# First MLP of a fused attention and two-MLP kernel: the order of up and down products at the ends of token blocks

**Profile.** One profiled execution on the slowest core, in us unless ns is written; L12 is line 12 of the kernel. 1 busy time (PEld: TensorE's weight loads), 2 busy tenths in 40 slices (PEclk: granted clock), 3 DMA queues, 4 the chain that ended last, 5 costly groups with the idle time before them and its releaser, 6 DMA issues.

```text
span 639.9 us, 10348 instructions
## 1 busy us (share of the span) xinstructions
PE 627.6 (98%) x3300; PEld 534.2 (83%) x3300; DVE 463.0 (72%) x796; ACT 349.3 (55%) x698; POOL 448.8 (70%) x519
## 2 busy tenths in 40 slices
PE   7999999999999999999999999999999999999998
PEld 4599999999999988888878888788888888888876
DVE  3799999999999976565545766754665678778660
ACT  2689999999989964333334433343332244452341
POOL 3698889898898785777767777756676876867000
PEclk9999999999999999999999999999999999999999
DMA  8946464464644612333232332333230000000001
GB/s 305 304 131 158 104 158 129 127 155 115 169 115 92 220 34 67 87 88 94 95 95 98 99 99 98 98 98 98 88 95 15 1 1 17 34 22 13 35 34 49
DMA packets 26136, 62.94 MB, mean 98 GB/s; under 512 B 3696, under 2 KB 9840, under 8 KB 26096
## 3 DMA queue, kind: packets, MB, share of 16 engines
q1 hardware_dynamic: 24368, 59.30, 32.1%
q10 hardware_dynamic: 1728, 3.15, 1.3%
HBM read 46.51 MB, written 4.72 MB: 80 GB/s over the span
## 4 chain that ended last, share of the span: by engine, by line
PE 56%; POOL 20%; issue 12%; DVE 6%; DMA 2%; ACT 2%; SPq 1%; POOLq 0%; ACTq 0%; DVEq 0%
PE banks L588 11%; PE banks L573 9%; POOL upl L1426 7%; POOL downl L1437 6%; PE banks L556 4%; PE banks L560 4%; POOL downh L1435 3%; PE banks L603 3%; PE banks L604 3%; PE banks L605 3%; DMA pair_t<-k_t 2%; PE banks L748 2%; PE banks L746 2%; PE banks L747 2%; PE banks L618 2%
## 5 line engine op out<-in xcount | busy, mean ns | idle before, releaser
L1453 POOL TENSOR_SCALAR probs<-probs,row_inv 128x768 f32<-128x768 f32 x96 | 87.1, 908 | 26.0 <-DVE row_inv L1076 25.4
L1082 DVE TENSOR_TENSOR probs_tl<-banks,probs_th 128x384 fp32r<-128x384 f32 x192 | 97.3, 547 | 7.0 <-ACT probs_th L863 5.5
L863 ACT CAST probs_th<-banks 128x384 fp32r<-128x384 f32 x192 | 82.7, 482 | 19.3 <-PE banks L573 16.8
L1062 DVE TENSOR_REDUCE neg_max<-banks 128x1 f32<-128x768 f32 x96 | 90.8, 946 | 1.6 <-PE banks L560 1.6
L852 ACT ACTIVATE probs<-banks,neg_max 128x768 f32<-128x768 f32 x96 | 88.1, 918 | 2.5 <-DVE neg_max L1062 2.3
L1056 DVE TENSOR_TENSOR gl<-gate,gh 128x512 fp32r<-128x512 f32 x48 | 41.5, 865 | 61.9 <-ACT gh L837 61.9
L573 PE MATMUL banks<-ident,probs 128*128 128x128 f32 x576 | 78.6, 272 | 0.0
L1437 POOL TENSOR_TENSOR downl<-gelu_raw,downh 128x512 fp32r<-128x512 f32 x48 | 75.5, 1572 | 4.0
L1426 POOL TENSOR_TENSOR upl<-gelu_raw,uph 128x512 fp32r<-128x512 f32 x48 | 71.0, 1480 | 7.1 <-ACT uph L825 6.8
L618 PE MATMUL banks<-gh,downh 128*128 128x512 f32 x192 | 74.9, 390 | 0.6 <-POOL downl L1437 0.6
L603 PE MATMUL banks<-xh,uph 128*128 (+1 forms) x192 | 74.9, 390 | 0.0
(11 more groups left out here) (168 smaller groups left out, 1387.0 us busy)
## 6 DMA issues: line engine op xcount, KB each, us to landing
gelu_raw<-w_gelu SPq DMA_DIRECT2D x48, 512.0 KB, 3.5
ln_raw<-w_ln SPq DMA_DIRECT2D x8, 512.0 KB, 4.2
pair_t<-q_t SPq DMA_DIRECT2D x4, 768.0 KB, 9.1
pair_t<-k_t SPq DMA_DIRECT2D x4, 768.0 KB, 11.6
v_raw<-v_r SPq DMA_DIRECT2D x16, 192.0 KB, 2.4
out<-gelu_raw ACTq DMA_DIRECT2D x12, 256.0 KB, 2.0
kq_raw<-k_t SPq DMA_DIRECT2D x14, 192.0 KB, 3.4
kq_raw<-q_t SPq DMA_DIRECT2D x14, 192.0 KB, 3.5
```

The lines of the kernel that those rows point to most:

```text
L1062: nc.vector.tensor_reduce(out=neg_max[:, col], in_=scores[n % 2], op=ALU.max, axis=mybir.AxisListType.XY, negate=True).then_inc(max_done, 1)
L1082: nc.vector.tensor_tensor(probs_tl[half % 2][at], pt_bank(n, c).rearrange("p (t s) -> p t s", t=CH), probs_th[half % 2][at].bitcast(F32), ...
L1453: nc.gpsimd.tensor_scalar(tile, tile, row_inv[:, n % NP:n % NP + 1], 1.0, ALU.mult, ALU.mult).then_inc(norm_done, 1)
```

**Starting point.**

- median of 3 runs: 642.77 us (642.07 to 643.94)
- profiled execution: its own time, its span: 641.6 us, 639.9 us
- TensorE matmul, busy: 627.6 us (98%)
- TensorE weight load, VectorE, ScalarE, GpSimd, busy: 83%, 72%, 55%, 70%
- granted clock of TensorE, mean: 1.00
- ScalarE, copy of a gate to gh (L837), mean: 621 ns
- chain that ended last, by engine: PE 56%, POOL 20%, issue 12%, DVE 6%

**Computes.**

```python
def _moe_ref(x, w_in, w_out):          # x 1536 x 512, w_in 512 x 2048, w_out 2048 x 512
    h = x @ w_in
    g = h * (1.0 / (1.0 + np.exp(-1.702 * h)))
    return (g @ w_out).astype(np.float32)

def reference(**kwargs):
    ...
    x = attn_out.transpose(0, 2, 1, 3).reshape(1536, 512)
    x = _moe_ref(x=x, ...)
    return _moe2_ref(x=x, ...)         # 512 -> 1024, softmax gate, layer norm, 1024 -> 512
```

**Change tried.** TensorE's last two down products of a block are placed between the next block's first up products, so that up and down alternate there as inside a block. ScalarE's copies of a block's sums, which came before the next block's first two gates, come after them.

```diff
-            def block_head(bl):
+            def block_turn(bl):
 
                 pe.wait_ge(xl_done, (bl + 1) * H)
                 up(bl, 0, 0)
+                down(bl - 1, FF // 2 - 1, 0)
                 up(bl, 0, 1)
+                down(bl - 1, FF // 2 - 1, 1, end=True)
...
             attention_turn(ITS, HEAD_LAG + AHEAD + 3, drain=True)
-            with pe.Fori(0, NBL - 1) as bl:
+            block_body(0)
+            with pe.Fori(1, NBL) as bl:
+                block_turn(bl)
                 block_body(bl)
-                block_tail(bl)
-                block_head(bl + 1)
-            block_body(NBL - 1)
...
             for at in range(1, NBL * PER):
                 if at == PER + 1:
                     act.wait_ge(ln_loaded, ITS * 16)
-                if at % PER == 0:
-                    x2_high(at // PER - 1)
                 for u in range(2):
                     gelu(at, u)
...
+                if at % PER == 0:
+                    x2_high(at // PER - 1)
```

**After the run.** The edit hardly moved the run time (-0.34%).

| | before | after |
|---|---|---|
| median of 19 runs each | 642.57 us (641.42 to 644.04) | 640.22 us (639.51 to 643.18) |
| profiled execution: its own time, its span | 641.6, 639.9 us | 640.41, 638.7 us |
| matmuls of the first MLP, first start to last start | 232.80 to 511.24: 278.44 us | 233.10 to 510.02: 276.92 us |
| chain that ended last: PE, POOL | 56%, 20% | 81%, 4% |

The ratio of the times is 0.9966 (95% interval 0.9958 to 0.9975), that is 2.2 us less, between 1.6 and 2.7 us. In the trace the first MLP got shorter by 1.52 us. (Its first two up products run among the last work of the attention, from 232.80 us on, and its last product follows behind some products of the second MLP; the stretch between, from about 248 us, is what the changed order bears on.)

The account below looks back on a forecast made before the run. TensorE was taken to bound the kernel, a matmul about every 0.23 us in the first MLP. Two ends x 0.52 = 1.0 us plus perhaps 0.2 from hiccups: 642.8 - 1.2 = 641.6 us, range 640.3 to 643.3.

Parts of the forecast that it names:

- within 0.3%: Whole kernel: time within 0.3% of before the change, chance 0.70; faster by over 0.3% had 0.20, slower 0.10.
- The wait for down weights: First MLP, two block ends: second of two successive down products waits for GpSimd's split; 0.42 + 0.10 = 0.52 us each, should vanish.
- The hiccup at the third up product: First MLP, 332.08 to 332.41: 0.10 us lost where the block loop turns; expected to move, not to go.
- the hiccups: First MLP, block ends: small late steps of TensorE, perhaps 0.2 us gained from them in the sum.
- The feared other side: Inner loop's end meets block loop's turn, TensorE's instructions late: 1 to 2 us at two or three places, 645 us; slower 0.10.
- ScalarE's side: After the last down product: gate copy 0.62 us, four sums 2.07 us; first out at 1.3 us, wanted at 2.7; fits.

**Why the prediction was right in direction and mechanism, and too small.**

The forecast was 641.6 us, 1.2 us less, with the most likely case "within 0.3%" (0.70). The kernel took 640.22 us, 0.34% less (interval 0.25 to 0.42%). That is a shade below the lower end of the range, 640.3; from the 642.77 us at which the forecast began, the measured ratio of 0.9966 gives 640.6 us, a shade inside. The direction and one of the two waits were foreseen; that the time came out near the range's edge is owed to the other wait, to the loop, and to a part that stays open.

**Main cause.** At the end of a block TensorE ran three down products and then three up products in a row, and the last of each three asked for its weights before GpSimd had split them: the low part of the last down weights, and the low part of the third up weights. The alternating order gives each of GpSimd's splits its usual time, and the first MLP went from 278.44 to 276.92 us. With the same old order put into the middle of blocks, at three and at six places, the kernel took 1.7 and 3.3 us longer than with none, some 0.56 us a place. At eight of these nine places TensorE first waited for GpSimd's down weights, at one for VectorE's gl, the low part of the gate: what the order takes away is the time for any operand of the product.

**The wait for down weights was the right mechanism, and its size nearly right.** The sum had 0.52 us at each end for it. With the other wait removed alone, by putting ScalarE's cast of the next up weights ahead of the tanh, 0.57 and 0.60 us were left at the two ends. The forecast spoke of two down products in a row; it is three. With the order up, down, down, up, in which only two follow each other, this wait did not come back (that kernel took 640.80 us). The alternative, that it is something of the block's end itself, fell for the greater part: the wait appears in mid-block too.

**The hiccup at the third up product was read wrongly; this step failed.** The forecast put the 0.1 us at 332.41 down to the turn of the block loop, and expected it to move, not to go. It was a wait as well: tanh, cast and GpSimd's low part ended at 332.26, and TensorE, which was due at 332.31, went on at 332.41. With the cast put ahead of the tanh, the hiccup vanished with the loop in place, and the first MLP got 0.36 us shorter. The sum had "perhaps 0.2" for the hiccups, although by its own reading they would stay; they were worth 0.37 us, as the steps behind each were slow too. The profile did not name this wait. In the waits of before (us in total, times, longest) it stands only as

```profile
PEld banks L603 <- issue: 0.7, 2, 0.4
```

"issue" says that no releaser was seen, not that there was none. The other engines' rows have to be looked at: the producer of the weights had ended 0.15 us before TensorE went on.

**The loop did cost something, but elsewhere.** With before's loop over blocks written out, each end lost 0.54 us instead of 0.79 and 0.75. The feared other side, 1 to 2 us at each place where the two loops' ends meet, was absent: in after no step at an end differs from 0.23 us, with the loop in place. The cost shows beside a stall. Inside the loop TensorE went on 0.24 to 0.28 us after the end of GpSimd's split of the down weights, and 0.10 to 0.11 us after it with the loop written out or in the first block, which stands outside of it. That it is hidden while TensorE has matmuls queued fits after's even steps; what in the loop causes it was not tried. In the time of the kernel without the loop it does not show (642.25 against 642.32 us).

**ScalarE's side was argued rightly.** The forecast had the four copies of a block's sums in time for the next block's first down product. They start 1.1 us after the start of the last down matmul, the first is out 0.5 us later, and the first bank is needed 2.95 us after that matmul's start. The move of the copies is no detail: with the new order on TensorE and the copies still ahead of both gates, the kernel took 654.34 us. Nor need their place be exact: between the two gates they cost the same as behind both (640.48 us, the first MLP 276.91 us).

**The remaining part is open.** The trace accounts for 1.52 us, the timing for 2.2 us (1.6 to 2.7), and a second series gave the same ratio, 0.9966, though its medians lie only 1.73 us apart. Two variants of the changed kernel have the same even first MLP, one with the copies between the gates and one with TensorE's inner loop partly written out; both had a ratio of 0.9975, which fits the 1.5 us. No profile shows a shorter part outside the first MLP, whose start varies by 0.5 to 0.65 us between two profiles of one kernel. So the gain shown is 1.5 us; whether the further 0.7 us is real and where it lies was not found.

**What to carry to other kernels.**

When two kinds of product alternate and each kind's operands are prepared by other engines at just the same pace, keep them alternating over block ends too: here three of one kind in a row asked for operands a product's length too early, two in a row did not, and the loss came at every block's end. Count for each buffer the time from release to next use against the time to refill it. Here one product, 2.7 us, lay between them, and GpSimd took 2.5 to 2.7 us from its wake-up to the end of its split, after which TensorE needed 0.1 to 0.3 us to go on. When such an order is changed, look for what in the helper engine's queue stands ahead of the preparation of the next operand; a block of copies there costs far more than its own length.

**What the runs showed of the hardware.**

```profile
328.32 1.29 POOL L1438 TENSOR_TENSOR downl<-gelu_raw,downh 128x512 fp32r<-128x512 f32 x1
```

```profile
328.00:332.00 4.00, 4.00 (x20) 3.30 (x19) 0.00 (x0) 0.00 (x0) 1.52 (x2) 1.00 0.15 51
```

It can go the other way as well. In the kernel with six places of the old order, at 355.8 us, gl took 1.75 us instead of 0.69 beside a split of 1.29 us:

```profile
355.75 1.29 POOL L1454 TENSOR_TENSOR downl<-gelu_raw,downh 128x512 fp32r<-128x512 f32 x1
355.84 1.75 DVE L1073 TENSOR_TENSOR gl<-gate,gh 128x512 fp32r<-128x512 f32 x1 [2.39 <-ACT gh L854]
```

The rows say which of the two is slowed: the one that starts later. In the trace of before, a gl that started up to 0.20 us ahead of a split took 0.69 us each time, and the split 1.64 to 1.84 us; a split that started 0.08 to 0.83 us ahead of a gl took 1.29 or 1.30 us each time, and the gl 1.02 to 1.75 us. The later one lost about the time for which the earlier one still ran, less some 0.14 us. At before's first end gl started at 321.92 and the split at 321.99.

With 1.29 us, before's last split would have ended at 323.28, ahead of the 323.61 at which TensorE wanted it; so without this contention there might be no first wait. That is worked out, not tried. It would not do to let the split go first: at 355.75 it did, and TensorE stood as long, for gl.

The Trainium skill, "GPSIMD Engine Reference", section "1. Specifications", says that GpSimd shares its SBUF interfaces with VectorE and contends with VectorE's instructions that have two SBUF inputs; these rows agree.
